# Attention and two expert layers on one core: moving expert 0's last products and the split of its second weights across two stage boundaries

### Which function is being tuned?

```python
# 1. delta-rule attention, per batch and head, state 48 x 48
for t in range(S):
    y[t] = q[t] @ state
    state = state + beta[t] * outer(k_n[t], v[t] - state.T @ k_n[t])
# 2. four experts, D = 384, F = 1024
for e in range(4):
    out += p[:, e:e + 1] * (np.maximum(x @ w1[e], 0.0) @ w2[e])
# 3. gated layer, F = 1536
return (1.0 / (1.0 + np.exp(-(x @ w_gate))) * (x @ w_val)) @ w_out
```

### What does the change do?

- The last four `up` of chunk 5 stand together, and the four `down` of chunk 5 stand inside group 0, in the places in which later groups have pieces. In group 0 the product into bank BE (S1 by T1) comes after them, and `under` ahead of `right`; ScalarE and VectorE follow that order there. Later groups keep their order.
- The second half of expert 0's first weights is split at the end of the attention block, into the tiles that held the first half, once the last first products there are done. The first `up` of chunk 0 also stands at the end of the attention block.
- The last window's x goes into the tiles of y instead of `xs`, in eight transfers instead of four.
- The Strassen sums T are stored one by one instead of four together; the blocks B21, B31, T3 are loaded ahead of the store of the last one, and the blocks T4, B22, B32 go into the tiles that held the split weights.
- The PSUM banks and the weight tiles are allocated once for all blocks; the gated layer's second x buffer is those weight tiles.

```diff
-        w1h = [sb(f"w1half_{part}", [P, KD, KH * P], F32R) for part in "hl"]
+        w1h = half
         w2h = [sb(f"w2half_{part}", [P, KH, KD * P], F32R) for part in "hl"]
         xs = [sb(f"xs_{part}", [P, KD, 2, P], F32R) for part in "hl"]
+        x_last = [[t[:, :, :].rearrange("p (t o) n -> p t o n", o=2) for t in y] for y in (yhi, ylo)]
...
                 def load_x(m):
                     for o in range(2):
                         sp.wait_ge(y_out[o], 64 * (m + 1))
-                    past(sp, up_rdy, KH * m)
-                    for dst, src in zip(xs, (x_hi, x_lo)):
+                    if m < NW - 1:
+                        past(sp, up_rdy, KH * m)
+                    for part, x in enumerate((x_hi, x_lo)):
                         for o in range(2):
                             tok = first_token(m, o)
-                            sp.dma_start(dst[:, :, o, :].bitcast(F32), src.rearrange("(t p) n -> p t n", p=P)
-                                         [:, :, tok:tok + P]).then_inc(x_in, 16)
+                            src = x.rearrange("(t p) n -> p t n", p=P)[:, :, tok:tok + P]
+                            if m < NW - 1:
+                                sp.dma_start(xs[part][:, :, o, :].bitcast(F32), src).then_inc(x_in, 16)
+                                continue
+                            for dst, rows in zip(x_last[part], (slice(0, 2), slice(2, KD))):
+                                sp.dma_start(dst[:, 0:rows.stop - rows.start, o, :].bitcast(F32),
+                                             src[:, rows]).then_inc(x_in, 16)
...
+                    if step == "low" and m == NW - 1 and f == KH - 1:
+                        act.wait_ge(early.raw_in, 64)
+                        for f in range(KH):
+                            cols = slice(P * f, P * (f + 1))
+                            copy(w1h[0][:, :, cols], early.raw1[:, :, cols]).then_inc(early.first_hi, 1)
...
+                    if step == "low" and m == NW - 1 and f == KH - 1:
+                        for f in range(KH):
+                            cols = slice(P * f, P * (f + 1))
+                            dve.wait_ge(early.first_hi, f + 1)
+                            nc.vector.tensor_tensor(w1h[1][:, :, cols], early.raw1[:, :, cols],
+                                                    w1h[0][:, :, cols].bitcast(F32),
+                                                    ALU.subtract).then_inc(early.first_lo, 1)
...
-                            pe.wait_ge(x_in, 64 * (m + 1))
+                            pe.wait_ge(x_in, 64 * (m + 1 + (m == NW - 1)))
...
+                pe.wait_ge(x_first_in, 32)
+                pe.wait_ge(early.first_lo, 1)
+                for kt in range(KD):
+                    for a, b in ((0, 1), (1, 0), (0, 0)):
+                        last = mm(bank[0][:, :], w1h[a][:, kt, 0:P], x_first[b][:, kt, :],
+                                  start=kt == 0 and (a, b) == (0, 1), stop=kt == KD - 1 and (a, b) == (0, 0))
+                last.then_inc(early.h_rdy, 1)
...
-        xpool = sb("xpool", [P, 9 * 2 * T], F32R)
+        xpool = sb("xpool", [P, 6 * 2 * T], F32R)
...
         def place(at, part):
             at %= NSLOT
+            if 6 <= at < 9:
+                return half[part][:, at - 6, :]
             t = room if at < 3 else xpool
-            at = 2 * (at % 3 if at < 3 else at - 3) + part
+            at = 2 * (at - 6 if at >= 9 else at % 3) + part
...
+                def store_total(s, i):
+                    sp.wait_ge(tl_done, 4 * s + i + 1)
+                    for part, src in enumerate((th, tl)):
+                        sp.dma_start(xc[part][s, :, i, :].bitcast(F32), src[:, i, :].bitcast(F32))\
+                            .then_inc(xc_out[i], 16)
...
-                        s = c // 2
-                        sp.wait_ge(tl_done, 4 * (s + 1))
-                        for part, src in enumerate((th, tl)):
-                            sp.dma_start(xc[part][s].bitcast(F32), src.bitcast(F32)).then_inc(xc_out[s], 16)
+                        for i in range(4 if c < NCK - 1 else 3):
+                            store_total(c // 2, i)
                 sp.wait_ge(h_rdy, KH * NCK)
-                for at in range(3, 9):
+                for at in (B21, B31, T3):
+                    load_block(at)
+                store_total(NS - 1, 3)
+                for at in (T4, B22, B32):
...
                     for f in range(KH + 1):
                         if c == 0 and f < KH:
                             pe.wait_ge(first1, f + 1)
-                        if f < KH:
+                        if f < KH and (c or f):
                             up(c, f)
-                        if f == 0:
+                        if f == 0 or c == NCK - 1:
                             continue
                         if c == 0:
                             pe.wait_ge(first2, f)
-                        if (c, f) != (NCK - 1, KH):
-                            down(c, f - 1)
+                        down(c, f - 1)
...
+                        elif k < KH:
+                            down(NCK - 1, k)
+
+                    if g == 0:
+                        pe.wait_ge(hl_done, KH * (NCK - 1) + 1)
                     if s == 0:
                         pe.wait_ge(w1_lo, NJ * (e - 1) + j + 1)
                     past(pe, ql_done, 4 * (g - 1) + 2)
@@ -1555,14 +1596,9 @@
                     if g:
                         pe.wait_ge(p5_copied, g)
                         product(BE, S1, T1, True).then_inc(p5_rdy, 1)
-                        piece(g - 1, 0)
-                    else:
-                        down(NCK - 1, KH - 1)
+                    last(0)
                     pe.wait_ge(b_seeded, g + 1)
                     product(BA, S2, T2).then_inc(u2_rdy, 1)
-                    if g == 0:
-                        pe.wait_ge(acc_done, TT * (NCK - 1) + 1)
-                        product(BE, S1, T1, True).then_inc(p5_rdy, 1)
                     last(1)
                     product(BB, A12, B21)
                     product(BB, A13, B31).then_inc(c11_rdy, 1)
@@ -1570,14 +1606,27 @@
                     pe.wait_ge(c_seeded, g + 1)
                     product(BC, S3, T3).then_inc(u3_rdy, 1)
                     last(3)
-                    pe.wait_ge(a_summed, g + 1)
-                    product(BA, S4, B22)
-                    product(BA, A13, B32).then_inc(c12_rdy, 1)
-                    last(4)
-                    pe.wait_ge(d_seeded, g + 1)
-                    product(BC, A22, T4)
-                    product(BC, A23, B31).then_inc(c21_rdy, 1)
-                    last(5)
+
+                    def right():
+                        pe.wait_ge(a_summed, g + 1)
+                        product(BA, S4, B22)
+                        product(BA, A13, B32).then_inc(c12_rdy, 1)
+
+                    def under():
+                        pe.wait_ge(d_seeded, g + 1)
+                        product(BC, A22, T4)
+                        product(BC, A23, B31).then_inc(c21_rdy, 1)
+
+                    if g:
+                        right()
+                        last(4)
+                        under()
+                        last(5)
+                    else:
+                        pe.wait_ge(acc_done, TT * (NCK - 1) + 1)
+                        product(BE, S1, T1, True).then_inc(p5_rdy, 1)
+                        under()
+                        right()
...
+                    def old(n):
+
+                        if g:
+                            act.wait_ge(ql_done, prev + n)
+                        else:
+                            act.wait_ge(hl_done, KH * (NCK - 1) + n + (n == 1))
+
                     act.wait_ge(p1_rdy, g + 1)
-                    past(act, ql_done, prev + 1)
+                    old(1)
                     copy(BB[:, :], BA[:, :]).then_inc(b_seeded, 1)
                     if g:
                         act.wait_ge(p5_rdy, g + 1)
                         act.wait_ge(d_summed, g)
                         copy(p5, BE[:, :]).then_inc(p5_copied, 1)
                     act.wait_ge(u2_rdy, g + 1)
-                    past(act, ql_done, prev + 3)
+                    old(3)
                     copy(BC[:, :], BA[:, :]).then_inc(c_seeded, 1)
+                    out(0, BB, c11_rdy)
+                    if g and renewed(g - 1):
+                        renew1(*renewed(g - 1))
+                    act.wait_ge(u3_rdy, g + 1)
+                    old(4)
+                    copy(BD[:, :], BC[:, :]).then_inc(d_seeded, 1)
                     if g == 0:
                         act.wait_ge(p5_rdy, g + 1)
                         act.wait_ge(tl_done, 4 * NS)
                         copy(p5, BE[:, :]).then_inc(p5_copied, 1)
-                    out(0, BB, c11_rdy)
-                    if g and renewed(g - 1):
-                        renew1(*renewed(g - 1))
-                    act.wait_ge(u3_rdy, g + 1)
-                    past(act, ql_done, prev + 4)
```

(60 more changed lines are left out.)

### What does the profiler show before the change?

How to read it: one execution, slowest core, us unless ns; L and a number is a source line. 1 busy time by engine, 2 the same in 40 slices (tenths; PEclk the granted TensorE clock), 3 DMA queues, 4 the chain that set the end, 5 groups by cost and what they waited for, 6 DMA issues and landing times. The chain is left out here.

```text
span 1637.3 us, 37649 instructions
## 1 busy us (share of the span) xinstructions
PE 1571.7 (96%) x15674; PEld 1399.5 (85%) x15674; DVE 826.6 (50%) x1473; ACT 525.3 (32%) x1008; POOL 347.5 (21%) x503
## 2 busy tenths in 40 slices
PE   4898999999989989999999999999899999999999
PEld 3787888888878979999999999999788888888887
DVE  5777888788533335555555555555542222222222
ACT  3334344444321332233322343232342222222222
POOL 4654554555314620003200131000000000000000
PEclk9899999999999999999999999999999999999999
DMA  5335443452257463032331241220120000000000
GB/s 131 75 88 131 103 121 94 112 126 75 80 198 270 161 225 116 1 116 81 113 116 52 65 136 62 84 78 1 48 98 20 1 20 0 20 0 19 0 20 20
DMA packets 183902, 134.05 MB, mean 82 GB/s; under 512 B 84384, under 2 KB 153376, under 8 KB 183744
## 3 DMA queue, kind: packets, MB, share of 16 engines
q1 hardware_dynamic: 183744, 131.78, 27.0%
HBM read 106.59 MB, written 25.17 MB: 80 GB/s over the span
## 5 line engine op out<-in xcount | busy, mean ns | idle before, releaser
L1400 DVE SCALAR_TENSOR_TENSOR acc<-ebank,pn,acc 128x384 f32<-128x384 f32 x312 | 189.0, 611 | 81.7 <-PE ebank L1485 81.7
L1484 PE MATMUL ebank<-w2sh,hpool 128*128 128x384 f32 x576 | 194.6, 338 | 0.0
L1485 PE MATMUL ebank<-w2sh,hpool 128*128 128x384 f32 x576 | 193.7, 336 | 0.0
L1483 PE MATMUL ebank<-w2sl,hpool 128*128 128x384 f32 x576 | 192.4, 334 | 0.0
L1441 DVE SCALAR_TENSOR_TENSOR hpool<-ebank,hpool 128x512 fp32r<-128x512 f32 x144 | 99.7, 692 | 156.6 <-ACT hpool L1354 156.6
L1354 ACT ACTIVATE hpool<-ebank 128x512 fp32r<-128x512 f32 x144 | 86.2, 599 | 240.3 <-PE ebank L1485 240.2
L1741 DVE TENSOR_TENSOR prod<-gbank,gate 128x512 f32<-128x512 f32 x72 | 49.7, 690 | 208.2 <-ACT gate L1688 208.2
L1483 PE MATMUL ebank<-xpool,wch 128*128 128x512 f32 x296 | 116.6, 394 | 6.3 <-DMA xpool<-x_lo 5.9
L1485 PE MATMUL ebank<-xpool,wch 128*128 128x512 f32 x296 | 118.5, 400 | 0.0
L1484 PE MATMUL ebank<-xpool,wcl 128*128 128x512 f32 x296 | 118.0, 399 | 0.0
L1484 PEld LDWEIGHTS ebank<-w2sh,hpool 128*128 128x128 f32 x576 | 108.0, 187 | 11.6
(11 more groups left out here) (209 smaller groups left out, 3637.6 us busy)
## 6 DMA issues: line engine op xcount, KB each, us to landing
xpool<-x_hi SPq DMA_DIRECT2D x34, 256.0 KB, 3.1
xpool<-x_lo SPq DMA_DIRECT2D x34, 256.0 KB, 4.1
xpool<-xc_hi SPq DMA_DIRECT2D x26, 256.0 KB, 5.4
xpool<-xc_lo SPq DMA_DIRECT2D x26, 256.0 KB, 5.9
brep<-in_beta SPq DMA_DIRECT2D x24, 256.0 KB, 5.6
k_raw<-in_k SPq DMA_DIRECT2D x12, 384.0 KB, 4.1
v_raw<-in_v SPq DMA_DIRECT2D x12, 384.0 KB, 6.1
q<-in_q SPq DMA_DIRECT2D x12, 384.0 KB, 6.1
```

What stands on the lines that cost most here:

```text
L1400: return nc.vector.scalar_tensor_tensor(out=rows, in0=src[:, 0:D], scalar=pn[:, tile, e:e + 1], in1=rows, op0=ALU.mult, op1=ALU.add)
L1483: mm(dst, stat[0], mov[1], start=first, stop=False, skip_group_check=True)
L1484: mm(dst, stat[1], mov[0], start=False, stop=False, skip_group_check=True)
L1485: return mm(dst, stat[0], mov[0], start=False, stop=last, skip_group_check=True)
```

### How fast was the old version?

| | |
|---|---|
| time, median of 3 runs | 1635.75 us (1633.92 to 1638.5) |
| the profiled execution: time, span | 1639.75 us, 1637.3 us |
| PE busy | 1571.7 us, 96% of the span |
| DVE, ACT, POOL busy | 826.6, 525.3, 347.5 us |
| last matmul of the attention block, first of the experts block | 476.13, 479.26 us |
| first matmul of chunk 5, of group 0, of group 1 | 565.11, 579.71, 599.20 us |
| PE idle in 460 to 480 us, in 560 to 600 us | 5.73, 6.35 us |
| granted clock in 466 to 468, 468 to 470, 480 to 482, 482 to 484 us | 0.62, 0.53, 0.53, 0.62 |
| granted clock in 484 to 486 us, in 600 to 700 us | 1.00, 1.00 |
| starts of 128x512 matmuls at clock 1.00, at the lower level | 0.23 us, 0.43 us apart |
| starts of 128x384 matmuls at clock 1.00 | 0.17 us apart |

### What did the forecast say?

TensorE was taken to bound the kernel nearly everywhere, so gains come only where it stands still or runs at low clock. 3.8 - 0.5 + 4.5 = 7.8 us takes 1635.75 to 1628.0 us, range 1625.0 to 1632.5.

### Faster or slower?

New time over old: 0.9965, so close to no change.

The changed kernel takes 1632.44 us (median of 13 runs, 1627.04 to 1635.11); the kernel before, run beside it, 1638.46 us (13 runs, 1630.81 to 1645.28). The ratio is 0.9965, with a 95% interval of 0.9949 to 0.9980: on 1635.75 us that is a gain of 5.7 us, between 3.3 and 8.3. The profiled execution took 1628.91 us, its span is 1627.0 us.

The account below looks back on a forecast made before the run.

Parts of the forecast that it names:

- Splitting early fills the pause at the boundary: Between attention and experts, the first `up` of 2.1 us fills TensorE's 2.79 us pause; some 0.6 us of meeting stays.
- The boundary also gives back 1.6 us of low clock: Behind the attention-to-experts pause, where the granted clock is 0.53, about 1.6 us of clock loss goes; boundary brings 3.8 us.
- Eight transfers for the last x cost 0.5 us: Ahead of the attention's last window, where x already holds TensorE 2.94 us, eight transfers take 0.5 us more.
- ScalarE seeds late and TensorE pauses for 2.9 us: Group 0: ScalarE's weight preparation delays the first seed; 2.9 us pause, about 1.7 us low clock; group 1 waits 0.8 us.
- With all first products up front: Chunk 5 and group 0: loads issued about 4 us earlier, covered by `down`; 5.4 us lost, not 9.9; gain 4.5 us.
- The strongest way to end slower: Group 0: late small stores and loads bring back the 5.9 us wait, boundary pause only moves; 1639 us; slower chance 0.04.
- The two large terms: Forecast gains of 3.8 us at the attention-to-experts boundary and 4.5 us in chunk 5 and group 0.

### Why the forecast gain was too large, and which reason was wrong

**The main cause.** More than half of the gain, 4.4 us of 5.7 by the medians, comes from storing the Strassen sums one by one as they become ready. The old kernel stores all four at once, 2 MB, and directly behind them it issues the loads for which TensorE waited 5.94 us. Its DMA queue of SyncE: two stores, the two loads of the first block, and for these loads the size and the time from issue to landing in us:

```profile
579.95 0.52 SPq L1196 DMA_DIRECT2D xc_hi<-hpool  x1
580.52 0.64 SPq L1196 DMA_DIRECT2D xc_lo<-hpool  x1
581.20 1.40 SPq L1164 DMA_DIRECT2D xpool<-x_hi  x1
582.64 1.19 SPq L1164 DMA_DIRECT2D xpool<-x_lo  x1
...
xpool<-x_hi SPq DMA_DIRECT2D x1, 256.0 KB, 7.4
xpool<-x_lo SPq DMA_DIRECT2D x1, 256.0 KB, 7.3
```

The same in the old kernel with the sums stored one by one and nothing else changed:

```profile
574.12 0.32 SPq L1197 DMA_DIRECT2D xc_hi<-hpool  x1
574.48 0.43 SPq L1197 DMA_DIRECT2D xc_lo<-hpool  x1
574.96 0.45 SPq L1164 DMA_DIRECT2D xpool<-x_hi  x1
575.45 0.46 SPq L1164 DMA_DIRECT2D xpool<-x_lo  x1
...
xpool<-x_hi SPq DMA_DIRECT2D x1, 256.0 KB, 3.6
xpool<-x_lo SPq DMA_DIRECT2D x1, 256.0 KB, 5.3
```

The second load ends TensorE's wait. Counted from the start of chunk 5, the old kernel issued it at 17.5 us and it took 7.3 us; with this one edit it was issued at 16.2 us and took 5.3 us. TensorE was ready for the block at 18.95 us in both, so its wait fell from 5.94 to 2.55 us. The first load came hardly earlier, at 15.7 us instead of 16.1. What changed is how much stood ahead of it in the queue. Chunk 5 and group 0 took 30.1 us instead of 34.0 (the mean of the old kernel's two profiles), and the kernel was 4.4 us faster, ratio 0.9973 (0.9955 to 0.9992).

In the changed kernel three of the four sums have gone when the first load is issued, and the fourth goes behind three blocks:

```profile
567.06 0.32 SPq L1204 DMA_DIRECT2D xc_hi<-hpool  x1
567.42 0.43 SPq L1204 DMA_DIRECT2D xc_lo<-hpool  x1
567.89 0.47 SPq L1195 DMA_DIRECT2D xpool<-x_hi  x1
```

There the first load is issued 9.6 us behind the start of chunk 5 and the wait for the block is gone altogether. But TensorE waits 3.03 us for ScalarE instead, and chunk 5 and group 0 take 30.4 us, no less than the 30.1 us with the stores alone.

With the whole change, but all four sums stored when the last is ready and all six block loads behind them, chunk 5 and group 0 took 40.0 us, and the kernel was 4.1 us slower than the old one. That isn't the price of the old stores alone: this kernel sent the 2 MB in eight stores, whose issue took 4.1 us instead of the 1.25 us of the old kernel's two.

The rest of the gain comes from the boundary: from the first matmul of the attention's last window to chunk 5, the four profiles that split the weights early average 94.98 us and the four that don't 97.72, a gain of 2.7 us. Accidents of the clock are in this average. With the time lost at the lower clock taken out by the granted clocks, the gain is 1.9 us, an estimate.

The Trainium skill, page "DMA: Bandwidth & Descriptors", section "Queues, rings and completion order", says that each DMA engine takes its descriptors in the order of the ring. These traces agree: the first load of 256 KB took 7.4 us to land behind the 2 MB of stores, and 3.6 us where only the last quarter of them stood directly ahead of it.

**Point by point.**

- *Splitting early fills the pause at the boundary and leaves some 0.6 us for the meeting of the engines.* Right: 0.47 us of pause are left of 2.79.
- *The boundary also gives back 1.6 us of low clock; 3.8 us in all.* The mechanism exists and its size was too large. The prediction took one profile for the rule. In three further profiles with the pause of 2.79 us (the old kernel again, and the two kernels that kept its boundary) the clock stayed at 1.00 behind it. On average the boundary gave 2.7 us. The early split also leaves a small wait for the second weights, 0.5 to 0.6 us, in three of four profiles, but not in the first of the changed kernel. The Trainium skill, page "TensorE: Matmul & The Clock Gate", section "What's actually happening", says of the start of a kernel that the number of slow matmuls is "run-variable". What these profiles show lies behind a pause, and it varies too: the same old kernel had the low clock there in one profile and not in the other.
- *Eight transfers for the last x cost 0.5 us.* Right: from the issue of the first of them to the first matmul of that window it took 5.1 to 5.4 us with four transfers and 5.7 to 6.1 us with eight (four profiles each), 0.6 us more in the mean. The pause itself was 2.64 us with four and 3.01 with eight in the mean; in the shortest with eight, 2.43 us, TensorE had reached that point 0.8 us later than in the others, counted from the last store of y.
- *ScalarE seeds late and TensorE pauses for 2.9 us, with some 1.7 us of low clock behind it; group 1 waits 0.8 us for bank BA.* Right in the changed kernel: 3.03 us, then granted clocks of 0.67, 0.50 and 0.98 over three stretches of 2 us, which is 1.7 us, and 0.81 us. With this part of the change alone the pause was 3.08 us and the low clock behind it cost some 2.9 us. With ScalarE's two last weight preparations put behind its seeds, that pause and its low clock were gone and the part took 27.9 us.
- *With all first products up front, the loads are issued about 4 us earlier and the second products cover them: a gain of 4.5 us.* **This is the step that failed.** The size was off, 3.6 us (34.0 less 30.4) instead of 4.5, and the reason was mostly wrong. With the old order of the products and the new stores TensorE waited only 2.40 or 2.55 us for the block, and chunk 5 and group 0 were done in 29.9 and 30.1 us; with the new order they need 30.4 or 31.4 us. So the stores by themselves take away 3.4 us of the wait. The new order and the loads ahead of the last store take away the other 2.5 us, and the wait for ScalarE's seed takes that back. Nor does the order alone bring the loads forward: with the new order and the sums stored together, the first store came 14.2 us after the start of chunk 5, 0.6 us earlier than in the old kernel, because ScalarE begins its part of the last sum only at 12.5 us (13.2 in the old kernel). The first load came at 18.3 us, of which 2.8 us are the slower issue of eight stores, and TensorE paid 3.19 us for the seed and 6.39 us for the block. The prediction named the stores only as a danger, never as the gain.
- *The strongest way to end slower: the small stores and loads come late, and the block wait returns behind the seed wait.* Small stores did the opposite. The kernel that holds all stores back to the end brings just this, 40.0 us.

The forecast was 1628.0 us, against 1632.44 measured; the kernel before, run beside it, measured 1638.46 us and not 1635.75. As gains, 3.8 - 0.5 + 4.5 = 7.8 us were forecast, and the stages give 2.7 - 0.6 + 3.6 = 5.7 us, against a measured 5.7 (3.3 to 8.3). The two large terms were too large by 1.1 and 0.9 us. That the second came so near its size is luck, since most of it has another cause than the one named.

Left open: whether the regrouping is worth something once ScalarE seeds in time. That kernel had the shortest chunk 5 and group 0 of all, 27.9 us, but no run has its order of ScalarE with the old order of products. What the old two stores would cost in the new order is open too.

### What carries over to other kernels?

When a load is late, look at what stands ahead of it in its queue, and when that could have gone, before moving compute in front of it. A store in four pieces, each sent when ready, was worth 3.9 us in this stage; the regrouping of the products on top of it was worth nothing as it stands. When a change bundles several edits, price each on its own; and take the cost of a clock drop from several profiles, since one pause in one profile may show it and the next may not.

### What did the runs show of the hardware?

- The length of a pause did not tell whether the low clock followed. A pause of 2.79 us was followed by it in one profile of four, and one of 2.55 us was; one of 2.40 us, followed by five shorter ones of 0.22 to 0.47 us, was not, nor was one of 1.64 us. Pauses of 3.03, 3.08 and 3.19 us were followed by it in all three profiles. Ahead of the attention's last window pauses of 2.44 to 3.46 us were followed by it in seven profiles, at some 1.7 us each by the granted clocks, and one of 2.43 us was not.
- Issuing a load takes longer with much ahead of it: the first load took 1.40 us to issue behind two stores of 1 MB and 0.47 us behind two of 256 KB. Behind eight of 256 KB, which had themselves taken 4.1 us to issue, it took 0.57 us.
- Nearly all scatter between runs of one program lies in the attention: from the start to its last window 461.44 and 466.15 us in two profiles of one kernel, with a granted clock of 0.96 and 0.93 over the first 200 us, and 1038.1 and 1038.3 us from group 1 to the end in the same two.
